# Three reorderings around the first expert of a mixture-of-experts kernel: GpSimd's w_out rows, the w2 load, and VectorE's weight lowering

**Profiler page.** How to read it: one execution, slowest core, us unless ns; L and a number is a source line. 1 busy time by engine, 2 the same in 40 slices (tenths; PEclk the granted TensorE clock), 3 DMA queues, 4 the chain that set the end, 5 groups by cost and what they waited for, 6 DMA issues and landing times.

```text
span 816.9 us, 17723 instructions
## 1 busy us (share of the span) xinstructions
PE 779.2 (95%) x5989; PEld 742.6 (91%) x5989; DVE 456.6 (56%) x1136; ACT 465.5 (57%) x980; POOL 531.1 (65%) x500
## 2 busy tenths in 40 slices
PE   7999996399999999999999999999999999999995
PEld 7888885389999999999999999999999999999995
DVE  6999997784665576358535863675365622330001
ACT  5777766052774287428733773377347635853653
POOL 8888882576875278528852885278538854954652
PEclk9999998599999999999999999999999999999998
DMA  6776692220130041004000400040004004100000
GB/s 197 215 219 209 197 337 99 102 92 2 63 123 1 30 155 30 11 21 164 21 23 7 166 19 30 4 173 10 30 22 153 11 30 154 30 1 31 1 1 29
DMA packets 33739, 65.68 MB, mean 80 GB/s; under 512 B 4560, under 2 KB 20944, under 8 KB 33280
## 3 DMA queue, kind: packets, MB, share of 16 engines
q1 hardware_dynamic: 27072, 50.36, 18.5%
q0 software_dynamic: 3136, 9.64, 3.6%
q10 hardware_dynamic: 3456, 4.72, 1.6%
HBM read 55.26 MB, written 9.44 MB: 79 GB/s over the span
## 4 chain that ended last, share of the span: by engine, by line
PE 85%; DVE 5%; POOL 3%; issue 3%; ACT 1%; SPq 1%; DMA 0%; DVEq 0%; ACTq 0%; POOLq 0%
PE o_ps L1470 8%; PE o_ps L1472 8%; PE o_ps L1471 8%; PE m_ps L1450 6%; PE m_ps L1454 6%; PE m_ps L1458 6%; PE o_ps L1410 3%; PE m_ps L1392 3%; PE o_ps L1412 3%; PE o_ps L1411 3%; PE m_ps L1390 3%; PE m_ps L1393 3%; PE a_ps L640 3%; PE y_ps L607 3%; PE xr_ps L583 2%
## 5 line engine op out<-in xcount | busy, mean ns | idle before, releaser
L1091 POOL TENSOR_TENSOR t_lo<-whole,t_hi 128x384 fp32r<-128x384 f32 x190 | 211.4, 1114 | 86.3 <-ACT t_hi L1176 84.4
L1119 POOL TENSOR_TENSOR whole<-whole,below 128x384 f32<-128x384 f32 x126 | 137.8, 1094 | 131.2 <-ACT below L1195 130.3
L1470 PE MATMUL o_ps<-w_out_hi,t_hi 128*128 128x384 f32 x378 | 127.7, 338 | 0.9 <-POOL t_lo L1091 0.8
L1472 PE MATMUL o_ps<-w_out_hi,t_lo 128*128 128x384 f32 x378 | 126.6, 335 | 0.0
L1471 PE MATMUL o_ps<-w_out_low,t_hi 128*128 128x384 f32 x378 | 126.4, 334 | 0.0
L1450 PE MATMUL m_ps<-y_hi,w_in_hi 128*128 128x384 f32 x288 | 99.6, 346 | 0.0
L1454 PE MATMUL m_ps<-y_hi,w_in_low 128*128 128x384 f32 x288 | 96.6, 335 | 0.0
L1191 ACT ACTIVATE whole<-m_ps 128x384 f32<-128x384 f32 x96 | 47.0, 490 | 64.9 <-PE m_ps L1458 62.3
L1175 ACT ACTIVATE whole<-m_ps 128x384 f32<-128x384 f32 x48 | 23.6, 492 | 94.5 <-PE m_ps L1390 81.0
L1195 ACT ACTIVATE below<-below 128x384 f32<-128x384 f32 x128 | 67.3, 526 | 16.8 <-ACT below L1192 0.8
L1470 PEld LDWEIGHTS o_ps<-w_out_hi,t_hi 128*128 128x128 f32 x378 | 71.0, 188 | 2.2 <-issue 1.7
(11 more groups left out here) (278 smaller groups left out, 1882.7 us busy)
## 6 DMA issues: line engine op xcount, KB each, us to landing
w_raw<-w SPq DMA_DIRECT2D x16, 1536.0 KB, 6.4
f_in<-f_t SPq DMA_DIRECT2D x48, 96.0 KB, 2.3
k_in<-k_t SPq DMA_DIRECT2D x48, 96.0 KB, 2.4
q_in<-q_t SPq DMA_DIRECT2D x48, 96.0 KB, 2.4
v_in<-v_rows SPq DMA_DIRECT2D x24, 192.0 KB, 2.7
x_scratch<-x_row ACTq DMA_DIRECT2D x24, 192.0 KB, 2.6
w_in_raw<-w_in SPq DMA_DIRECT2D x1, 3072.0 KB, 11.5
w_out_raw<-w_out SPq DMA_DIRECT2D x1, 3072.0 KB, 21.0
```

The costliest lines, as they stand in the source:

```text
L1091: nc.gpsimd.tensor_tensor(t_lo[n % RING][:], whole[n % 3][:], t_hi[n % RING][:], ALU.subtract).then_inc(lo_made, 1)
L1119: nc.gpsimd.tensor_tensor(tile[:], tile[:], below[m % 2][:], ALU.subtract).then_inc(g_made, 1)
L1470: nc.tensor.matmul(o_ps[t][:], hi[:, rows], w_out_hi[:, m, :], start=(m == 0), stop=False)
L1472: ins = nc.tensor.matmul(o_ps[t][:], lo[:, rows], w_out_hi[:, m, :], start=False, stop=(m == MI - 1))
```

**Timings so far.**

| what | value |
|---|---|
| time, median of 3 runs | 818.75 us (818.48 to 819.1) |
| time of the profiled execution | 818.85 us |
| span of the profiled execution | 816.9 us |
| mean granted TensorE clock | 0.978 |
| TensorE matmul busy | 779.2 us (95%) |
| TensorE weight load busy | 742.6 us (91%) |
| GpSimd busy | 531.1 us (65%) |
| ScalarE busy | 465.5 us (57%) |
| VectorE busy | 456.6 us (56%) |
| chain that ended last | TensorE 85%, VectorE 5%, GpSimd 3%, issue 3% |

**Task.**

```python
def _moe_ref(x, w_gate, w1, w2):
    # N = 3072 tokens, D = 384, E = 8 experts, F = 1024, cap = N // E = 384
    logits = x @ w_gate
    order = np.argsort(-logits.flatten())
    # greedy: the best open (token, expert) pair first, at most cap tokens per expert
    ...
    for e in range(E):
        mask = assigned == e
        h = np.maximum(x[mask] @ w1[e], 0.0)
        out[mask] = h @ w2[e]

def _moe2_ref(x, w_in, w_out):          # w_in 384 x 2048, w_out 2048 x 384
    h = x @ w_in
    g = np.where(h > 0.0, h, np.exp(np.minimum(h, 0.0)) - 1.0)
    return g @ w_out
```

**Patch.** Four edits. (1) In expert 0 the rows of w_out are lowered in another spread over the hidden tiles: behind tiles 0 to 7 came 2, 2, 2, 2, 2, 1, 0, 0 rows and come now 0, 1, 2, 2, 2, 1, 0, 0, with three rows behind the last tile; row 15 stays where it was. (2) Expert 1's w2 is asked for only when ScalarE has raised the first piece of expert 1's w1. (3) In expert 0 VectorE begins to lower expert 1's weights one tile earlier and in another order. (4) Seven visits of expert 0 are placed at other steps.

```diff
             elif start:
-                visits = {("h", 3): 0, ("h", 4): 1, ("h", 5): 2, ("y", 2): 3, ("y", 3): 4, ("h", 7): 5, ("y", 5): 6, ("y_end", 0): 7,
+                visits = {("h", 3): 0, ("y", 1): 1, ("y", 2): 2, ("h", 6): 3, ("h", 7): 4, ("y", 4): 5, ("y_end", 0): 6, ("y_end", 2): 7,
                           ("g01", 0): 8, ("g", 2): 9, ("g", 4): 10, ("o", 0): 11, ("g", 6): 12, ("g", 7): 13, ("g", 8): 14, ("g", 9): 15}
@@ SyncE, load(k, slot): between the loads of w1 and w2
                     sp.wait_ge(used, k * NT + (MH - NT))
                     sp.sem_inc(load_turn, 1)
+                    if k == 1:
+                        sp.wait_ge(w1_upper, PIECES + 1)
+                        sp.sem_inc(load_turn, 1)
                 sp.dma_start(w2_raw[:], ...).then_inc(w2_loaded, 16)
@@ GpSimd, expert(k, slot, start, routing, last)
+                rows_by = [ROWS_AHEAD + made for made in (0, 0, 1, 3, 5, 7, 8, 8, 8)]
                 for n in range(MH):
                     lower(k, n)
                     if start:
-                        for row in range(ROWS_AHEAD + 2 * n, min(ROWS_AHEAD + 2 * n + 2, MI - 1)):
+                        for row in range(rows_by[n], rows_by[n + 1]):
                             lower_w_out(row)
                     if not start and n == 3:
                         store(k + -1, 1 - slot)
+                if start:
+                    for row in range(rows_by[MH], MI - 1):
+                        lower_w_out(row)
@@ VectorE, expert(k, slot, start, last)
-                dve.wait_ge(lo_made, k * NT + MH + (12 if start else 6 if last else 10))
+                dve.wait_ge(lo_made, k * NT + MH + (11 if start else 6 if last else 10))
                 if start:
-                    lower_first(k + 1, [0])
+                    lower_first(k + 1, range(2))
                     x_lower_part(k + 1, 0, r_ps)
-                    lower_first(k + 1, range(1, PIECES))
+                    lower_first(k + 1, [2])
+                    lower_second(k + 1, 0)
                     x_lower_part(k + 1, 1, r_ps)
-                    lower_second(k + 1, 0)
                     x_lower_part(k + 1, 2, r_ps)
                     lower_second(k + 1, 1)
                     lower_second(k + 1, 2)
```

**Outcome.** The kernel needs nearly the same time, 0.3% less.

The changed kernel takes 816.75 us (median of 8 runs, 816.28 to 816.85) against 818.91 us for the kernel before in the same session: ratio 0.997, 95% interval 0.9959 to 0.9981, or 2.16 us less. The profiled execution took 816.75 us, its span 814.8 us (816.9 before).

The account below looks back on a forecast made before the run. TensorE was taken to bound the kernel, so only its two waits could yield time; -1.15 - 0.3 - 0.4 + 0.1 = -1.75 gives 817.0 us, 8 times in 10 between 816.3 and 818.4.

Parts of the forecast that it names:

- The wait at the second hidden tile: TensorE's wait in expert 0 for GpSimd's low part, before the second hidden tile's product with w2: goes entirely, -1.15 us.
- The break before the last two hidden tiles' products: TensorE's break at 197.5 in expert 0: should go too, as GpSimd has fewer operations there, -0.3 us.
- The wait in the dense block: TensorE's 0.6 us wait for a GpSimd low part slowed beside VectorE: -0.4 us, since part of the overlap stays.
- The visit behind the first dense tiles: The one re-placed visit of expert 0 where VectorE's 2.4 us per round fit only tightly: +0.1 us.
- The late w2 load: Expert 1's w2 load: w1 lands sooner, sparing ScalarE a wait off the path: 0.
- The way to a slower time: Late w2 or VectorE's earlier burst beside GpSimd makes TensorE wait 2 to 3 us before expert 0's end: about 820 us.

Follow-up runs that it names:

- the last four changes: Kernel before with rows and VectorE's part alone, 816.40 us; changed kernel with VectorE's old order, 817.18, its old start, 817.34, or visit 7 one step earlier, 816.95.

**Why the prediction was right, and what it had wrong.**

The kernel became 2.16 us faster (818.91 to 816.75); 817.0 was predicted, with a sum of -1.75. The main cause is as forecast: two waits of TensorE, which bounds the kernel, for low parts that GpSimd makes. With nothing but the new spread of w_out's rows and VectorE's earlier and re-ordered lowering the kernel is as fast, 816.40 us.

- *The wait at the second hidden tile, counted as -1.15.* Right in kind: with no row of w_out ahead of it the low part is done at 180.38 and the whole wait goes. (It was forecast for 179.4; both low parts ran beside VectorE and took 3.10 us together, and there were 1.7 us to spare.) The term was too small: measured from the first hidden tile's product, the same matmul comes 1.35 us earlier (1.09 us by the clock of the trace, since that product itself came 0.27 us later). The wait was read off the idle time shown, and part of a wait lies hidden behind the shown end of the last matmul: the small matmul ahead of this wait is shown as 0.18 us long, though without the wait the next starts 0.04 us after it (with the rows' spread changed alone), so 0.14 us was hidden and 1.15 + 0.14 = 1.29.
- *The break before the last two hidden tiles' products, -0.3.* Measured -0.36, and -0.39 with the rows alone.
- *The wait in the dense block, -0.4.* The mechanism was right: GpSimd's operation went from 2.11 to 1.01 us once VectorE wasn't lowering beside it. The size was wrong, -0.87 at that matmul less 0.13 given back in the next expert's first tiles. Again 0.63 us of idle time were 0.87 us of delay (the three transposes ahead of it are shown as 0.49 us long, and without the wait the next matmul starts 0.25 us after they do), and I had held back a third for overlap that might remain; at this operation none did, and where it remained (1.99 us at 238.86) TensorE didn't wait. It takes both halves: with VectorE's old order the low part takes 2.12 us and TensorE waits 0.44 us for it; with its old start it takes 2.12 us too, and TensorE waits 0.40 us for VectorE's part of x just before. The Trainium skill, page "Perfetto Trace Analysis", section "Optimizing Scalar/DVE Operations", says that the two engines share an SBUF read port, so that work moved from one to the other might not help; the trace agrees in so far as 1.0 us became 2.1 beside VectorE.
- *The visit behind the first dense tiles, +0.1.* It cost 0.27: VectorE ended its comparison at 202.28 and the visit ran at 202.42. Placing the visit before it one step earlier only turned this into a wait of 0.2 us for y.
- *The late w2 load, counted as 0 because w1 would land sooner and ScalarE's wait was off the path.* This step failed, though the sum didn't show it. w1 does not come noticeably sooner (6.35 against 6.53 us from request to use). Alone the edit is indeed worth nothing (818.64 against 818.58), but in the changed kernel it is worth 1.6 us: with w2 early again the kernel takes 818.30 us. It pays for a stop of TensorE that the re-placed visits bring, which alone make the kernel 2.07 us slower. I had both edits near zero; their true values cancel only together. That the sum came out was luck in this point.
- *The way to a slower time* that I named, w2 asked for too late or VectorE's earlier burst in GpSimd's way, was not what threatened: with the re-placed visits it is w2 too early that costs.

How the stop arises. TensorE stands still at a matmul that waits for nothing, the same one each time, and in each of the three kernels that have the stop it goes on 2.4 us after a packet of 16 KB on the instruction queue q8 (43 packets and 0.70 MB in a whole run). In the kernels without the stop the packet comes at least 3.1 us before that matmul. The packet in question is the one nearest to the loads of w1 and w2; times are starts in us, "after" counts from the request for w1:

| visits | w2 | w1 asked for | packet | after | TensorE |
|---|---|---|---|---|---|
| old (before) | early | 219.65 | 226.7 | 7.1 | no stop |
| old, rows alone | early | 218.07 | 224.5 | 6.4 | no stop |
| old, VectorE's part alone | early | 219.44 | 225.7 | 6.3 | no stop |
| old, rows and VectorE's part | early | 218.17 | 224.6 | 6.5 | no stop |
| old, w2 alone | late | 219.55 | 225.1 | 5.5 | no stop |
| old, rest changed | late | 218.29 | 224.0 | 5.8 | no stop |
| new alone | early | 219.94 | 229.7 | 9.8 | resumes 232.13 |
| new, rows | early | 218.24 | 228.1 | 9.8 | resumes 230.41 |
| new, all but w2 | early | 218.16 | 228.0 | 9.8 | resumes 230.33 |
| new and w2 | late | 220.08 | 227.5 | 7.4 | no stop |
| new, all (changed) | late | 218.36 | 225.8 | 7.4 | no stop |
| new, all, VectorE's old order | late | 218.24 | 225.6 | 7.4 | no stop |
| new, all, VectorE's old start | late | 218.21 | 225.6 | 7.4 | no stop |
| new but visit 7 earlier, all | late | 218.67 | 224.3 | 5.6 | no stop |

In the kernel before, the matmul in question starts at 230.15, 10.5 us after w1 is asked for. So the packet has until 10.5 - 2.4 = 8.1 us. At 7.4 it is in time; at 9.8 it is late by 1.7, and the ledger's stop is 1.68 to 1.71. That 3 MB of weights in one go delay it is shown by the late w2 load: it alone moves the packet from 9.8 to 7.4 us and ends the stop. That the packet holds TensorE's instructions is inferred, from the constant 2.4 us and from a count: from 120 us on, the kernel before has 38 such packets, and between two of them TensorE runs 253 of its matmuls and weight loads on average. The Trainium skill, page "Runtime: NRT & Kernel Launch", section on instruction fetch mechanics, says that each engine's instructions come in blocks of 16 KiB, 256 instructions, over a DMA queue while it works, and that this is mostly hidden; size and count agree, and here it is not hidden.

Open: why the re-placed visits delay this packet by 1.6 us or more even with w2 late (5.5 or 5.8 against 7.4). Visit 7 decides it: one step earlier, with all else as changed, the packet came 5.6 us after w1's request. That place also puts VectorE's lowering of y back behind eight visits instead of seven. Which engine's program matters was not tried.

Open too: how safe an early w2 is with the old visits, where the packet has 1.0 to 1.8 us to spare. Where the last four changes were measured, 9 of 22 executions of the two such kernels (7 of 15 of the kernel before, 2 of 7 with rows and VectorE's part alone) took about 2 us longer than the rest, and none of 21 executions with the late w2; that this was the same stop is not shown, for no trace of such an execution was kept, and none of 60 earlier ones of the kernel before was so long.

**What to carry to other kernels.**

Where one engine bounds the kernel, list its few waits and ask which operation stands in line ahead of the one awaited; moving two operations that could wait (3.83 us together beside a busy VectorE) away saved more than the wait shown. Measure such a gain by laying the two traces over each other at the same matmul, not by idle time. An edit that re-orders instructions can be worth zero on paper and still cost a stop, here most likely of instruction supply, when a large load runs at the same time: look for "issue" waits in the middle of a stream without semaphores, and try a gap between large loads. Test edits apart before keeping them all; here two of four carry the gain, and the late w2 load costs nothing measurable and may guard against the stop.

**What the runs showed of the hardware.**

- A late packet of instructions can cost much for its size: beside 3 MB of loads at 370 to 430 GB/s one 16 KB packet came 2.4 us later than beside the first 1.5 MB alone, and TensorE stopped for 1.7 us in the trace of each of the three kernels. All nine runs of the one with the visits alone are as long as that trace (820.37 to 821.02 us). That it is the packet TensorE waits for is inferred.
- Of two loads of 1.5 MB asked for 0.56 us apart the first is hardly slowed by the second: from request to first use 6.5 us with it, 6.35 us without.
- A GpSimd operation of 128x384 fp32 that takes 1.0 us took 2.0 to 2.1 us beside VectorE's lowering of weights.
- The moment at which TensorE's clock rises before expert 0 varies from execution to execution, and the first "y" starts anywhere from 178.45 to 178.93 us, a spread as large as several of these effects. Not all of it reaches the end: three kernels with the re-placed visits that began 0.29 to 0.36 us before the changed kernel had lost about 0.2 us of it by 187.1 us.
